# Sums of six output-weight units made in advance on GpSimd and kept in DRAM

**Profiler page.** How to read it: one execution, slowest core, us unless ns; L and a number is a source line. 1 busy time by engine, 2 the same in 40 slices (tenths; PEclk the granted TensorE clock), 3 DMA queues, 4 the chain that set the end, 5 groups by cost and what they waited for, 6 DMA issues and landing times.

```text
span 885.0 us, 17155 instructions
## 1 busy us (share of the span) xinstructions
PE 870.3 (98%) x6716; PEld 809.7 (91%) x6716; DVE 579.1 (65%) x707; ACT 397.9 (45%) x626; POOL 352.5 (40%) x335
## 2 busy tenths in 40 slices
PE   8999999999999999999999999999999989999998
PEld 7888788887889999999999999999999989999998
DVE  5655655455677676566757678865768967767664
ACT  4554444445634344334434465443545544333341
POOL 0100000002463326232443245612009899888881
PEclk9999999999999999999999999999999999999999
DMA  7545435354431114111321137654356724443331
GB/s 238 142 111 156 136 111 159 109 154 156 137 108 63 32 50 181 49 48 49 131 108 49 48 128 241 191 170 127 105 165 175 210 86 156 154 139 125 124 115 49
DMA packets 105183, 110.28 MB, mean 125 GB/s; under 512 B 31904, under 2 KB 82976, under 8 KB 104480
## 3 DMA queue, kind: packets, MB, share of 16 engines
q1 hardware_dynamic: 105120, 109.43, 39.2%
HBM read 76.23 MB, written 33.18 MB: 124 GB/s over the span
## 4 chain that ended last, share of the span: by engine, by line
PE 44%; DVE 3%; POOL 1%; DMA 1%; issue 1%; ACT 0%; SPq 0%; DVEq 0%
PE banks L1581 19%; PE banks L1333 16%; PE banks L923 5%; PE banks L952 3%; DVE wq L263 1%; DVE g L1425 1%; DVE part_ops L1538 1%; DMA part_raw<-g_raw_dram 0%; DMA w_raw<-in_w_out 0%; DVE g L1427 0%; POOL part_raw L1511 0%; POOL part_raw L1513 0%; POOL w_raw L217 0%; POOL w_raw L219 0%; ACT wq L257 0%
## 5 line engine op out<-in xcount | busy, mean ns | idle before, releaser
L923 PE MATMUL banks<-xc,wc 128*128 128x384 f32 x1008 | 200.4, 337 | 0.5 <-DVE c L1085 0.5
L923 PEld LDWEIGHTS banks<-xc,wc 128*128 128x128 f32 x1008 | 171.2, 188 | 10.4 <-ACT s L1003 3.9
L1581 PE MATMUL banks<-wq,part_ops 128*128 128x256 f32 x1323 | 170.7, 285 | 3.8 <-DVE part_ops L1538 3.8
L1581 PEld LDWEIGHTS banks<-wq,part_ops 128*128 128x128 f32 x1323 | 164.8, 194 | 3.9 <-issue 3.9
L1333 PE MATMUL banks<-xc,wq 128*128 128x384 f32 x798 | 143.6, 335 | 2.1 <-DVE g L1425 2.1
L1333 PEld LDWEIGHTS banks<-xc,wq 128*128 128x128 f32 x798 | 138.5, 188 | 3.3 <-DVE g L1425 2.7
L1538 DVE TENSOR_TENSOR part_ops<-part_raw,part_ops 128x1024 fp32r<-128x1024 f32 x72 | 101.7, 1449 | 47.7 <-ACT part_ops L1526 47.7
L198 POOL TENSOR_TENSOR w_raw<-w_raw 128x256 f32<-128x256 f32 x32 | 25.9, 809 | 222.7 <-DMA w_raw<-in_w_units 222.7
L1526 ACT CAST part_ops<-part_raw 128x1024 fp32r<-128x1024 f32 x72 | 65.5, 941 | 98.5 <-PE banks L1581 66.9
L952 PE MATMUL banks<-pg,wprod_hi 128*128 128x256 f32 (+1 forms) x384 | 104.5, 339 | 1.3 <-DVE pg L1090 1.1
L278 POOL TENSOR_TENSOR x_sum<-x_raw 128x768 f32<-128x768 f32 x6 | 12.5, 2076 | 192.7 <-DMA x_raw<-x_raw_dram 167.8
(11 more groups left out here) (96 smaller groups left out, 1395.1 us busy)
## 6 DMA issues: line engine op xcount, KB each, us to landing
g_raw_dram<-g SPq DMA_DIRECT2D x96, 192.0 KB, 2.4
part_raw<-g_raw_dram SPq DMA_DIRECT2D x36, 384.0 KB, 3.0
w_raw<-in_w_units SPq DMA_DIRECT2D x32, 384.0 KB, 2.9
k_raw<-in_kT SPq DMA_DIRECT2D x16, 320.0 KB, 3.4
q_raw<-in_qT SPq DMA_DIRECT2D x16, 320.0 KB, 4.2
stage<-r_dram SPq DMA_DIRECT2D x32, 144.0 KB, 3.0
x_raw_dram<-stage SPq DMA_DIRECT2D x16, 288.0 KB, 3.3
x_raw<-x_raw_dram SPq DMA_DIRECT2D x3, 1536.0 KB, 6.8
```

The costliest lines, as they stand in the source:

```text
L923: last = pe.matmul(bank, ff.wc[u % 2][:, w, i, k * P:(k + 1) * P], x[:, a, k, :], start=(i in (P1, P2, P5) and t == 0 and k == 0), stop=(t ...
L1581: last = pe.matmul(acc(q, i), parts.ops[e % 3][:, a, i, k * P:(k + 1) * P], ff.wq[2 * c + k][:, w, i, :], start=(c == 0 and k == 0 and t = ...
```

**Timings so far.**

- time, median of 3 runs: 890.45 us (887.74 to 890.45)
- profiled execution, its own time: 886.76 us
- profiled execution, span: 885.0 us
- TensorE matmul busy: 870.3 us, 98%
- VectorE busy: 579.1 us, 65%
- ScalarE busy: 397.9 us, 45%
- GpSimd busy: 352.5 us, 40%
- mean DMA rate: 125 GB/s

**Reference program.**

```python
def _attn_ref(q, k, v, w_phi):            # q, k, v: (4, 8, 576, 64), w_phi: (64, 128)
    def phi(x):
        proj = np.einsum('bhsd,df->bhsf', x, w_phi)
        proj = proj - np.max(np.abs(proj), axis=-1, keepdims=True)
        return np.concatenate([np.exp(proj), np.exp(-proj)], axis=-1)
    q_p, k_p = (phi(q), phi(k))
    kv = np.einsum('bhsf,bhsd->bhfd', k_p, v)
    z = np.sum(k_p, axis=2)
    num = np.einsum('bhsf,bhfd->bhsd', q_p, kv)
    den = np.einsum('bhsf,bhf->bhs', q_p, z)[..., None] + 1e-06
    return (num / den).astype(np.float32)
def _moe_ref(x, w1, w2, w3, w_out):       # x: (2304, 512), d_ff = 1024
    return ((x @ w1) * (x @ w2) @ w3 @ w_out).astype(np.float32)
def _moe2_ref(x, w_in, w_out):            # x: (2304, 512), d_ff = 2048
    r = np.maximum(x @ w_in, 0.0)
    return ((r * r) @ w_out).astype(np.float32)
# reference: heads joined to (2304, 512), then _moe_ref, then _moe2_ref
```

**Change tried.** Of the eight units of the second weight, the first two are made as before. For the other six, the four raw blocks are loaded into `part_raw`, a buffer that is not yet in use, in the middle of the hidden stage; GpSimd makes the four sums there, and seven blocks are stored to a new DRAM tensor. At the end of the hidden stage the seven blocks are loaded into the slots of `w_raw`, and ScalarE waits for that load instead of GpSimd's sums. GpSimd's order becomes: two units, six units ahead (with the sums of the last x block between them), then the first three parts. The first use of `part_raw` as a part (part 1) waits for the last of the six stores.

```diff
+PREP_AHEAD = PREP_OUT + 2
...
-def out_unit_sums(pool, ff, u):
-
-    b12, b11, b21, t2, t1, t3, t4, b22 = (ff.w_raw[w_slot(u)][:, i * W_COLS:(i + 1) * W_COLS] for i in range(8))
-    pool.wait_ge(ff.w_loaded[w_slot(u)], 32 * (u // 2 + 1))
+def load_summed_unit(sp, ff, hid, ws_dram, u):
+    raw, loaded = ff.w_raw[w_slot(u)], ff.w_loaded[w_slot(u)]
+    src = ws_dram[u - PREP_AHEAD]
+    sp.wait_ge(hid.ahead_stored, 16 * (u - PREP_AHEAD + 1))
+    sp.dma_start(raw[:, W_COLS:5 * W_COLS], src[:, 0:4 * W_COLS]).then_inc(loaded, 16)
+    sp.dma_start(raw[:, 5 * W_COLS:8 * W_COLS], src[:, 4 * W_COLS:7 * W_COLS]).then_inc(loaded, 16)
+
+
+def out_unit_sums(pool, ff, u, raw, loaded, landed):
+
+    b12, b11, b21, t2, t1, t3, t4, b22 = (raw[:, i * W_COLS:(i + 1) * W_COLS] for i in range(8))
+    pool.wait_ge(loaded, landed)
     pool.tensor_tensor(t1, b12, b11, ALU.subtract).then_inc(ff.s1_made, 1)
...
 def w_hi(act, ff, u, part):
     raw, hi, lo = w_parts(ff, u, part)
-    act.wait_ge((ff.s2_made, ff.s4_made)[part], u + 1)
+    if u < PREP_AHEAD:
+        act.wait_ge((ff.s2_made, ff.s4_made)[part], u + 1)
+    else:
+        act.wait_ge(ff.w_loaded[w_slot(u)], 32 * (u // 2 + 1))
...
+        def load_ahead(u):
+            n, src = u - PREP_AHEAD, wo_dram[u - PREP_OUT]
+            sp.wait_ge(hid.ahead_stored, 16 * n)
+            sp.dma_start(hid.part_raw[:, 0:3 * W_COLS], src[:, 0:3 * W_COLS]).then_inc(hid.ahead_loaded, 16)
+            sp.dma_start(hid.part_raw[:, 7 * W_COLS:8 * W_COLS], src[:, 3 * W_COLS:4 * W_COLS])\
+              .then_inc(hid.ahead_loaded, 16)
+
+        def store_ahead(u):
+            sp.wait_ge(ff.s4_made, u + 1)
+            sp.dma_start(ws_dram[u - PREP_AHEAD], hid.part_raw[:, W_COLS:8 * W_COLS]).then_inc(hid.ahead_stored, 16)
...
                 sp.wait_ge(ff.wc_lo, 2 * (u - 1))
-                load_out_unit(sp, ff, wo_dram, u)
+                load_summed_unit(sp, ff, hid, ws_dram, u)
+            if r in range(8, 20, 2):
+                store_ahead(PREP_AHEAD + (r - 8) // 2)
...
+            if r in range(6, 18, 2):
+                load_ahead(PREP_AHEAD + (r - 6) // 2)
...
-        out_unit_sums(pool, ff, PREP_OUT)
-        out_unit_sums(pool, ff, PREP_OUT + 1)
-        x_sums(pool, ff, SUPERS + 2)
-        x_last_sum(pool, ff, SUPERS + 2)
-        part_sums(0)
-        out_unit_sums(pool, ff, PREP_OUT + 2)
-        out_unit_sums(pool, ff, PREP_OUT + 3)
-        part_sums(1)
-        for j in range(4, UNITS - 2):
-            out_unit_sums(pool, ff, PREP_OUT + j)
-        part_sums(2)
-        for j in range(UNITS - 2, UNITS):
-            out_unit_sums(pool, ff, PREP_OUT + j)
+        for u in range(PREP_OUT, PREP_AHEAD):
+            out_unit_sums(pool, ff, u, ff.w_raw[w_slot(u)], ff.w_loaded[w_slot(u)], 32 * (u // 2 + 1))
+        for n in range(UNITS - 2):
+            if n == 3:
+                x_sums(pool, ff, SUPERS + 2)
+            if n == 4:
+                x_last_sum(pool, ff, SUPERS + 2)
+            out_unit_sums(pool, ff, PREP_AHEAD + n, hid.part_raw, hid.ahead_loaded, 32 * (n + 1))
+        for e in range(3):
+            part_sums(e)
...
         if e == 0:
             sp.wait_ge(ff.xc_lo, COMBOS * 2 * SUPERS)
+        elif e == 1:
+            sp.wait_ge(hid.ahead_stored, 16 * (UNITS - 2))
```

More of the change, by code:

```diff
@@ L1175, in __init__ @@
         self.c21_copied = sem("hid_c21_copied")
+        self.ahead_loaded = sem("ahead_loaded")
+        self.ahead_stored = sem("ahead_stored")
         self.made = [sem(f"g{n}_made") for n in ("12", "11", "21", "22")]
@@ L1205, in __init__, with hidden @@
         self.out_stored = [sem(f"out_stored{i}") for i in range(2)]
-def hidden(ff, hid, banks, wu_dram, wo_dram, y_dram, g_dram):
+def hidden(ff, hid, banks, wu_dram, wo_dram, ws_dram, y_dram, g_dram):
     def y_bank(v):
@@ L1657, in build @@
         y_dram = nc.dram_tensor("y_raw_dram", (SUPERS, P, KD, SB), F32, kind="Internal").ap()
+        ws_dram = nc.dram_tensor("w_sum_dram", (UNITS - 2, P, 7 * W_COLS), F32, kind="Internal").ap()
         g_dram = nc.dram_tensor("g_raw_dram", (NQ, 4, P, 4, 2, P), F32, kind="Internal").ap()
@@ L1688, in build @@
         ff.xq = ff.xc[0:X_EARLY] + [hid.xq7]
-        third = hidden(ff, hid, banks, w_units, w_out2, y_dram, g_dram)
+        third = hidden(ff, hid, banks, w_units, w_out2, ws_dram, y_dram, g_dram)
         last, (load_part, part_sums, out_product, part_lo, part_hi) = output(ff, hid, parts, banks, g_dram, out)
```

**After the run.** Faster: a run takes 0.83% less time than it did.

| | before | after |
|---|---|---|
| time, median of 7 runs beside each other | 888.01 us (884.88 to 891.44) | 881.5 us (880.32 to 881.88) |
| profiled execution, its own time | 886.76 us | 881.44 us |
| profiled execution, span | 885.0 us | 879.6 us |
| TensorE's waits from 500 us on | 5.9 us | 1.7 us |
| GpSimd busy | 352.5 us | 346.8 us |

The ratio after to before, estimated from all these runs, is 0.9917, 95% interval 0.99 to 0.9934: 7.4 us (5.9 to 8.9 us) of 888. The two medians by themselves are 6.5 us apart, the two means 7.3 us.

What follows compares the result with a forecast made beforehand. The prediction took TensorE to bound the kernel, waiting only 5.9 us from 500 us on. It summed 3.6 us of stall and 1.6 us of clock to 5.2 us, so 890.45 us became 885.3 us, range 882.5 to 889.0.

Steps and rivals of the forecast that it cites:

- the mechanism at the stall: Before the fourth part: without the last unit's four GpSimd sums, saving 4.3 us before its casts, GpSimd makes part 3 at once.
- The stall before the fourth part: TensorE's 3.8 us wait before the fourth part's first matmul was to shrink to 0.2 us, a gain of 3.6 us.
- the next limit: Before the fourth part: VectorE's four weight subtractions (5.4 us) and part 3's first (1.4 us) let TensorE restart near 709.4.
- The clock behind the stall: After the stall before the fourth part: granted clock 0.57 for 4 us, 21 matmuls where about 34 were possible; 1.6 us back.
- The drain of the hidden stage: As the hidden stage drains: two TensorE waits, together 2.1 us, from VectorE's backlog were to stay, perhaps a little shorter.
- The baseline: Whole kernel before the change: 890.45 us, from which the forecast gain of 5.2 us was taken.
- The way to the other side: Hidden stage: SyncE's ordered waits delay g's stores and first parts' loads, several us of new waits: 893 us; slower 0.07.

**Why the prediction was wrong: a term missing, one too large, and a baseline too high.**

The prediction said 885.3 us, range 882.5 to 889.0, for a kernel at 890.45 us. Measured were 881.5 us and a ratio of 0.9917 (0.99 to 0.9934), that is 7.4 us less than the 888.01 us of before, where 5.2 us had been forecast. The direction and the mechanism at the stall were right; a second place of gain was missed, and the sum was off.

Two of the forecast's errors partly cancel. The traces show a gain of 6.9 us instead of 5.2: 2.9 us from the hidden stage that the forecast put at nothing, 1.6 us less than forecast at the stall, and 0.3 us more behind it. Taken off the 890.45 us that the forecast started from, 6.9 us would have given 883.6 us, inside the range; and the forecast 5.2 us taken off 888.01 us would have given 882.8 us, inside it too. Only the missed gain and the high baseline together put the time below 882.5 us.

**The main cause.** GpSimd's block sums of the six late weight units stood, in order, in front of work that TensorE needed, at two places. The change takes them away from both. Counted in the traces from one same matmul near the end of the hidden stage to the end, the kernel before took 207.71 us and the changed one 200.85 us, 6.86 us less. With only the third to the sixth unit made ahead it took 204.71 us (3.0 less), with only the last two made ahead 203.80 us (3.9 less). The two halves add up to the whole, with one trace of each kernel.

**The stall before the fourth part: right in kind, 1.6 us too large.** The prediction held that the 3.8 us of stall end a chain of the last unit's load, its four sums and then part 3's sums on GpSimd, and that with the four sums gone TensorE restarts within 0.2 us. With only the last two units made ahead the stall did fall, but to 1.85 us, and in the changed kernel to 1.71 us; that stretch became 2.04 us shorter instead of 3.6. The step that failed is the guess at what would bind next: it named VectorE's subtractions and did not price the load of part 3. SyncE, which issues loads in order, waits until 696.66 us for VectorE to free the slot of the last weight unit, and only behind that unit's load does it issue part 3's, at 698.8 us; it lands at 705.2 us. With the load of part 3 issued ahead of that wait, at 689.9 us, the stall was gone altogether, the way from that same matmul to the end was another 1.92 us shorter, and the kernel took 879.72 us. The transfer itself took no less (6.3 us from issue to landing, against 5.9), so the late issue cost the time, and not the unit's load ahead of it in the queue. In that run VectorE's split of part 3, named as the next limit, was ready about 1 us before TensorE needed it.

**The clock behind the stall: right.** Predicted were 1.6 us back. After a stall of 3.75 us the granted clock was 0.57 for 4 us, which is the lower of its two levels (1.2 GHz of 2.4) for most of that stretch, and 42 matmuls took 6.76 us. After the remaining stall of 1.71 us the clock stayed at 1.00 and the same 42 took 5.26 us, 1.5 us less. To the end of the span the gain is 1.89 us; the other 0.4 us lie behind TensorE's last matmul and are not the clock's.

**The drain of the hidden stage: missed, 2.9 us.** The prediction put the 2.1 us of waits on VectorE's sums down to VectorE's own backlog and let them stay. This is the other step that failed. They went altogether, and the stretch became 2.93 us shorter: the 2.1 us of waits, and 0.9 us in which TensorE had been slower next to them, for a reason that stays open. The backlog had a source that the change removes: about 15 us earlier ScalarE, which works in order, stood 3.46 us before a weight cast until GpSimd had summed that unit; VectorE stood 3.92 us for the cast, and the copies that the hidden products need waited behind it. TensorE did not wait then, but when VectorE had the first parts to split as well, its sums came too late twice. With the third to the sixth unit summed in place again this came back as it was: a wait of 3.7 us on ScalarE, 1.8 us on TensorE and a drain of 21.18 us, against 21.29 before and 18.36 after.

**Not contention by itself.** A rival cause of the drain is that VectorE's weight subtractions (128x768) took 1.49 us beside a busy GpSimd and 0.95 us beside an idle one. The Trainium skill states the mechanism, in SBUF — State Buffer, section "Who interferes with whom": a VectorE instruction with two SBUF inputs contends with a GpSimd instruction that reads SBUF. The durations here agree. But with GpSimd kept busy by sixteen subtractions that nobody waits for, VectorE's took 1.36 to 1.50 us again and the drain still took 18.41 us without any wait of TensorE; what was left of it were 4.5 us of ScalarE's waits for VectorE's sums of g, against 1.8 us in the changed kernel and 8.0 us before. That contention may have made the backlog worse where ScalarE's wait had begun it; no run has the wait without the contention, so its share there stays open.

**The baseline.** 890.45 us was the median of three runs; seven gave 888.01 us and 26 gave 889.03 us, with 883.39 to 894.96 as their ends. The median of three was 2.4 us too high for the comparison, within what such a spread allows. The slower of the 26 runs have the lower mean granted clock (0.999 in the fastest, 0.990 in the slowest, 0.996 on average), and so has the kernel that keeps the long stall (0.996), while the kernels with a stall of at most 1.9 us average 0.999. That would fit a stretch of half clock behind the long stall whose length varies from run to run. It is not shown: no trace was taken of a run at 0.990, and the runs of kernels without the long stall lie 1.6 to 5.7 us apart too.

**The way to the other side did not come.** It was that SyncE's new waits for sums and stores delay the stores of g until TensorE waits, at 893 us. Those stores took 4.4 us in the median from issue to landing instead of 2.4, but in the hidden stage of the changed kernel TensorE waited for nothing.

**What to carry to other kernels.**

When work is taken off an engine that runs in order, follow every engine that waited for it, and also those that only stood behind the waiting one in its queue: the price may appear 15 us later and under another engine's name, here as VectorE's backlog for a wait of ScalarE on GpSimd. For the wait that ends last, list all its inputs with their landing times; the next limit was a load that could be issued early but stood in SyncE's order behind a wait for a slot, and issuing the urgent load first took away what was left. To tell a late issue from a slow transfer, compare the times from issue to landing. Where a stall brings the clock down, count the slow stretch behind it too, and do not build on the median of three runs where 26 runs spread by 11 us.

**What the hardware showed beyond what was expected.**

- After a wait of 3.75 us TensorE ran at a granted clock of 0.57 for the next 4 us, after one of 1.71 us at 1.00. So the cost of these two waits is not proportional to their length.
- GpSimd's block sums of 128x256 took 0.72 us at their shortest and 1.80 us at their longest, and VectorE's of 128x768 0.95 to 1.50 us. Both sides pay when they meet: in the changed kernel GpSimd's four sums of part 3 took 0.72 to 0.74 us while VectorE mostly waited, and the next one, beside VectorE's split, 1.71 us.
- 11 MB more of transfers (110.28 to 121.29 MB), most of them in the hidden stage, cost TensorE nothing: from 560 to 650 us, where it waited in neither trace, the DMA share went from 0.45 to 0.73.
